# The first head's K split in three, its Q in two, and a new order of GpSimd's first copies, in an attention and two-MoE kernel

**Profiler page.** The page is one execution under the profiler, slowest core; times in us unless marked ns, Lnnn a source line. Parts: engine busy times, 40 slices in busy tenths (PEclk is TensorE's granted clock), DMA queues, the critical chain, the costliest instruction groups (busy, mean ns, idle before and its releaser), DMA issues.

```text
span 861.6 us, 14274 instructions
## 1 busy us (share of the span) xinstructions
PE 832.3 (97%) x4942; PEld 709.3 (82%) x4943; DVE 506.7 (59%) x819; ACT 379.5 (44%) x708; POOL 371.7 (43%) x338
## 2 busy tenths in 40 slices
PE   7999999999999979999999999999989999989996
PEld 7787878788779869898989989898978888868885
DVE  4776867767666666555564646565525632976235
ACT  2665656556544136152342516162552322865233
POOL 5767977877926564233241515133310211323112
PEclk9999999999999989999999999999999699999999
DMA  8644425243103010201111111101061161795310
GB/s 198 189 97 104 103 70 138 70 108 100 29 1 99 1 30 20 72 27 49 50 49 49 50 50 39 60 1 50 1 232 62 33 224 49 265 324 191 130 38 26
DMA packets 29878, 74.96 MB, mean 87 GB/s; under 512 B 3575, under 2 KB 3575, under 8 KB 29824
## 3 DMA queue, kind: packets, MB, share of 16 engines
q1 hardware_dynamic: 27424, 67.35, 25.9%
q0 software_dynamic: 2240, 6.30, 2.2%
q10 hardware_dynamic: 160, 0.59, 0.3%
HBM read 69.50 MB, written 5.77 MB: 87 GB/s over the span
## 4 chain that ended last, share of the span: by engine, by line
PE 83%; DVE 5%; DMA 4%; issue 2%; ACT 2%; POOL 2%; DVEq 0%; SPq 0%; POOLq 0%; ACTq 0%
PE L L615 20%; PE L L527 19%; PE ring L488 8%; PE scores L454 8%; PE L L754 7%; PE L L728 7%; PE ring L467 6%; PE L L512 2%; DVE negmax L995 2%; PE scores L476 1%; ACT a L787 1%; PE L L736 1%; DMA out<-o,destc 1%; PE PM L635 1%; DMA xr<-token_rows,sourcec 1%
## 5 line engine op out<-in xcount | busy, mean ns | idle before, releaser
L1521 POOL TENSOR_TENSOR hl<-rq,hh 128x288 fp32r<-128x288 f32 x84 | 70.6, 841 | 176.5 <-ACT hh L855 173.7
L615 PE MATMUL L<-w2dh,hh 128*128 128x512 f32 x288 | 113.7, 395 | 0.0
L615 PE MATMUL L<-w2dh,hl 128*128 128x512 f32 x288 | 112.9, 392 | 0.0
L615 PE MATMUL L<-w2dl,hh 128*128 128x512 f32 x288 | 112.8, 392 | 0.0
L1116 DVE SCALAR_TENSOR_TENSOR acc<-L,pw,acc 128x512 f32<-128x512 f32 x72 | 54.0, 750 | 99.4 <-PE L L615 99.2
L787 ACT ACTIVATE a<-scores,negmax 128x1152 f32<-128x1152 f32 x72 | 87.9, 1221 | 40.6 <-DVE negmax L995 40.6
L995 DVE TENSOR_REDUCE negmax<-scores 128x1 f32<-128x1152 f32 x72 | 97.0, 1349 | 1.7 <-PE scores L454 1.5
L454 PE MATMUL scores<-KT,QTh 128*128 128x384 f32 x240 | 82.9, 362 | 2.2 <-ACT a L787 1.7
L467 PE MATMUL ring<-ident,a 128*128 128x128 f32 x576 | 79.4, 276 | 2.9 <-DVE aT L1000 1.6
L467 PEld LDWEIGHTS ring<-ident,a 128*128 128x128 f32 x576 | 64.7, 141 | 15.8 <-issue 7.4
L527 PE MATMUL L<-xTh,wh 128*128 128x288 f32 x224 | 68.8, 307 | 4.8 <-DVE wl L958 4.6
(11 more groups left out here) (237 smaller groups left out, 1966.0 us busy)
## 6 DMA issues: line engine op xcount, KB each, us to landing
raw<-in_v SPq DMA_DIRECT2D x48, 512.0 KB, 6.1
rawK<-in_kT SPq DMA_DIRECT2D x32, 288.0 KB, 4.9
rawQ<-in_qT SPq DMA_DIRECT2D x30, 288.0 KB, 6.0
half<-in_w SPq DMA_DIRECT2D x16, 512.0 KB, 4.7
half<-in_w SPq DMA_DIRECT2D x8, 1024.0 KB, 5.3
V<-in_vr SPq DMA_DIRECT2D x16, 288.0 KB, 3.0
token_rows<-acc SPq DMA_DIRECT2D x9, 256.0 KB, 2.0
rawQ<-in_qT ACTq DMA_DIRECT2D x2, 288.0 KB, 5.0
```

Source lines behind the costliest of these rows:

```text
L615: last = pe.matmul(L2[tt % L2_BANKS][:], h[:, f, cols], w[:, f, :], start=(n == 0), stop=(n == 3 * FHT - 1))
L1521: pool.tensor_tensor(hl[:, f, cols], rq[i][:], hh[:, f, cols].bitcast(F32), ALU.subtract) \
```

**Old kernel.**

| what | value |
|---|---|
| time, median of 3 (lowest, highest) | 860.2 us (859.98, 860.45) |
| the profiled execution's own time | 863.37 us |
| span of its profile | 861.6 us |
| TensorE busy | 832.3 us (97%) |
| VectorE busy | 506.7 us (59%) |
| ScalarE busy | 379.5 us (44%) |
| GpSimd busy | 371.7 us (43%) |
| mean granted TensorE clock | 0.98 |
| bytes over the span | 74.96 MB, mean 87 GB/s |

**Task.**

```python
def _attn_ref(q, k, v):                      # 2 x 8 heads, 1152 rows, head dimension 64
    q_pool = q.reshape(B, H, S // 2, 2, D).mean(axis=3)
    scores = scale * np.matmul(q_pool, k.transpose(0, 1, 3, 2))
    scores = scores - np.max(scores, axis=-1, keepdims=True)
    attn = np.exp(scores)
    attn = attn / (np.sum(attn, axis=-1, keepdims=True) + 1e-09)
    return np.matmul(attn, v)

def _moe_ref(x, domain_probs, w1, w2):       # 1152 tokens of 512, 4 experts, hidden 1024
    p = domain_probs / (domain_probs.sum(-1, keepdims=True) + 1e-09)
    for e in range(E):
        out += p[:, e:e + 1] * (np.maximum(x @ w1[e], 0.0) @ w2[e])
    return out

def _moe2_ref(x, expert_emb, tau, w1, w2):   # 8 experts, one per token by the largest logit
    ...
    for e in range(E):
        h = np.maximum(x[mask] @ w1[e], 0.0)
        out[mask] = gate_w[mask, None] * (h @ w2[e])
    return out

# the whole: attention, then _moe_ref on its output, then _moe2_ref on that
```

**Patch.** The first head's K arrives in three pieces of 384 keys with a semaphore each, its Q in two pieces (256 and 320 query columns). K's high part is copied by ScalarE (pieces 0 and 2) and GpSimd (piece 1), and VectorE makes the low part piece by piece. The scores of tile 0 wait for each piece of K and for the first piece of Q only; those of tile 2 wait for the second piece of Q. ScalarE issues five transfers where it issued two, SyncE five where it issued two. The matmuls on `ident` go from 23 and 13 to 12 and 4. GpSimd's `share_x` becomes `share_k` and `share_q`, and for the first pair it runs K of head 0, the split of head 1's K, K of head 1 and then both Q copies. VectorE puts the second part of head 0's Q after the maximum of tile 0, and its low part after that of tile 1.

```diff
@@ -28,9 +28,9 @@
 LEAD = 3
 V_STEP = (5, TPP)
 N_STEP = {2: ((0, 0), (1, 2)), 3: ((2, 0), (3, 2)), 4: ((FULL, 0),)}
-WARM = 23
-WARM_LOADED = 13
-KCUT = SEQ // 2
+WARM = 12
+WARM_LOADED = 4
+QA = 2 * P
 Y_DONE = 4
 N_DONE = sum(len(blocks) for blocks in N_STEP.values())
 SC = 3
@@ -328,7 +328,7 @@
             j, k = g // TPP, g % TPP
             return N_STEP[k] if j and k in N_STEP else ()
 
-        names = """k_hi_right consts_in kq_in0 kq_in1 v_in0 v_in1 k_hi k_lo q_sum q_scaled q_hi q_lo kx_ready qx_ready s_ready max_ready
+        names = """k0_in0 k0_in1 k0_in2 k0_hi k0_lo qa_in qb_in qa_sum qa_hi qa_lo consts_in kq_in0 kq_in1 v_in0 v_in1 k_hi k_lo q_sum q_scaled q_hi q_lo kx_ready qx_ready s_ready max_ready
             exp_ready den_ready rinv_ready t_ready0 t_ready1 t_ready2 nb_ready a_out0 a_out1 a_out2 o_ready o_low o_high spread_ready y_ready pads_ready emb_in
             x_hi x_lo w1_hi w1_lo w2_hi w2_lo l1_ready h_hi l1_free l2_ready l2_free
             pool_step ident_ready emb_sq emb_sqrt emb_step en_t en_ready x1t_ready x1t_copied
@@ -388,7 +388,11 @@
             for w in (1, 2):
                 for d in range(DT):
                     sp.sem_inc(S[f"raw{w}_in{d}"], 16 * E1)
-            load_k(0, 0)
+            sp.sem_inc(S["kq_in0"], 64)
+            for c in range(SC):
+                keys = slice(c * SW, (c + 1) * SW)
+                for half in (slice(0, DH), slice(DH, P))[:1 if c == 0 else 2]:
+                    sp.dma_start(rawK[0][half, keys], kT[0][:, keys]).then_inc(S[f"k0_in{c}"], 16)
             load_kq(1, 1)
             load_v(0, 0)
             load_v(1, 1)
@@ -432,7 +436,11 @@
                 j, k = g // TPP, g % TPP
                 if g == XT and chunks[0] == 0:
                     pe.wait_ge(S["pads_ready"], 4)
-                if chunks[0] == 0 and (k == 0 or k == XT):
+                if g == 0:
+                    pe.wait_ge(S["qa_lo"], 1)
+                elif g == 2:
+                    pe.wait_ge(S["q_lo"], 1)
+                elif chunks[0] == 0 and (k == 0 or k == XT):
                     pe.wait_ge(S["k_lo"], 2 * j + (k == XT) + 1)
                     pe.wait_ge(S["q_lo"], 2 * j + (k == XT) + 1)
                 if chunks[0] == 0 and k == XT:
@@ -443,6 +451,10 @@
                 heads = ((0, X_COLS[0]), (1, X_COLS[1])) if k == XT else \
                     ((tile_head(k)[0], q_cols(*tile_head(k))),)
                 for c in chunks:
+                    if g == 0 and c < SC - 1:
+                        pe.wait_ge(S["k0_lo"], c + 1)
+                    elif g == 0:
+                        pe.wait_ge(S["k_lo"], 1)
                     keys = slice(c * SW, (c + 1) * SW)
                     terms = [(QTh[s][:, cols], KT[s]) for s, cols in heads]
                     if k == XT:
@@ -560,7 +572,7 @@
 
             for i in range(WARM):
                 pe.matmul(ring[1][:, 0:P], ident[:], ident[:], start=True, stop=True)
-            pe.wait_ge(S["kq_in0"], 64)
+            pe.wait_ge(S["k0_in0"], 32)
             for i in range(WARM_LOADED):
                 pe.matmul(ring[1][:, 0:P], ident[:], ident[:], start=True, stop=True)
             for g in range(LEAD):
@@ -766,9 +778,11 @@
             act.sem_inc(S["w1_hi"], DT * E1)
             act.sem_inc(S["w2_hi"], DT * E1)
 
-            for half in (slice(0, DH), slice(DH, P)):
-                act.dma_start(rawQ[0][half, :, :], qT[0].rearrange("d (f q) -> d f q", f=POOL)) \
-                    .then_inc(S["kq_in0"], 16)
+            act.dma_start(rawK[0][DH:P, 0:SW], kT[0][:, 0:SW]).then_inc(S["k0_in0"], 16)
+            for name, cols in (("qa_in", slice(0, QA)), ("qb_in", slice(QA, QS))):
+                for half in (slice(0, DH), slice(DH, P)):
+                    act.dma_start(rawQ[0][half, :, cols], qT[0].rearrange("d (f q) -> d f q", f=POOL)[:, :, cols]) \
+                        .then_inc(S[name], 16)
 
             def weights_hi(which, n, parts=range(DT)):
 
@@ -798,11 +812,15 @@
                     at_least(act, S["y_ready"], Y_DONE * j)
                 copy(o[s * DH:(s + 1) * DH, 0:HALF], bank(("V", j, s))[0:DH, 0:HALF]).then_inc(S["o_low"], 1)
 
-            act.wait_ge(S["kq_in0"], 64)
-            copy(KT[0][:, KCUT:SEQ], rawK[0][:, KCUT:SEQ]).then_inc(S["k_hi_right"], 1)
+            act.wait_ge(S["k0_in0"], 32)
+            copy(KT[0][:, 0:SW], rawK[0][:, 0:SW]).then_inc(S["k0_hi"], 1)
+            act.wait_ge(S["qa_sum"], 1)
+            copy(QTh[0][:, 0:QA], qs[:, 0:QA], scale=SCALE).then_inc(S["qa_hi"], 1)
+            act.wait_ge(S["k0_in2"], 32)
+            copy(KT[0][:, 2 * SW:SEQ], rawK[0][:, 2 * SW:SEQ]).then_inc(S["k0_hi"], 1)
+            exp_tile(0)
             act.wait_ge(S["q_sum"], 1)
-            copy(QTh[0][:, 0:QS], qs[:], scale=SCALE).then_inc(S["q_hi"], 1)
-            exp_tile(0)
+            copy(QTh[0][:, QA:QS], qs[:, QA:QS], scale=SCALE).then_inc(S["q_hi"], 1)
             exp_tile(1)
             act.wait_ge(S["q_sum"], 2)
             copy(QTh[1][:, XW:AW], qs[:], scale=SCALE).then_inc(S["q_hi"], 1)
@@ -1047,31 +1065,38 @@
                     tt_(y[:, cols].rearrange("p (i q) -> p i q", q=P), o[:, cols].rearrange("p (i q) -> p i q", q=P),
                         nb, ALU.mult).then_inc(S["y_ready"], 1)
 
-            def sum_q(s):
-                dve.wait_ge(S[f"kq_in{s}"], 64)
-                if s:
-                    dve.wait_ge(S["q_lo"], 1)
-                tt_(qs[:], rawQ[s][:, 0, :], rawQ[s][:, 1, :], ALU.add).then_inc(S["q_sum"], 1)
-
-            def low_q(s):
-                cols = slice(0, QS) if s == 0 else slice(XW, AW)
-                dve.wait_ge(S["q_hi"], s + 1)
-                dve.scalar_tensor_tensor(out=QTl[s][:, cols], in0=qs[:], scalar=SCALE, in1=QTh[s][:, cols].bitcast(F32),
-                                         op0=ALU.mult, op1=ALU.subtract).then_inc(S["q_lo"], 1)
+            def low_q(s, cols):
+                to = cols if s == 0 else slice(cols.start + XW, cols.stop + XW)
+                return dve.scalar_tensor_tensor(out=QTl[s][:, to], in0=qs[:, cols], scalar=SCALE,
+                                                in1=QTh[s][:, to].bitcast(F32), op0=ALU.mult, op1=ALU.subtract)
 
             dve.sem_inc(S["w1_lo"], DT * E1)
             dve.sem_inc(S["w2_lo"], DT * E1)
-            sum_q(0)
+            def first_low_k(c):
+                keys = slice(c * SW, (c + 1) * SW)
+                return tt_(KT[0][DH:P, keys], rawK[0][DH:P, keys], KT[0][DH:P, keys].bitcast(F32), ALU.subtract)
+
+            dve.wait_ge(S["qa_in"], 32)
+            tt_(qs[:, 0:QA], rawQ[0][:, 0, 0:QA], rawQ[0][:, 1, 0:QA], ALU.add).then_inc(S["qa_sum"], 1)
+            dve.wait_ge(S["k0_hi"], 1)
+            first_low_k(0).then_inc(S["k0_lo"], 1)
+            dve.wait_ge(S["qa_hi"], 1)
+            low_q(0, slice(0, QA)).then_inc(S["qa_lo"], 1)
             dve.wait_ge(S["k_hi"], 1)
-            tt_(KT[0][DH:P, 0:KCUT], rawK[0][DH:P, 0:KCUT], KT[0][DH:P, 0:KCUT].bitcast(F32), ALU.subtract)
-            dve.wait_ge(S["k_hi_right"], 1)
-            tt_(KT[0][DH:P, KCUT:SEQ], rawK[0][DH:P, KCUT:SEQ], KT[0][DH:P, KCUT:SEQ].bitcast(F32),
-                ALU.subtract).then_inc(S["k_lo"], 1)
-            low_q(0)
+            first_low_k(1).then_inc(S["k0_lo"], 1)
+            dve.wait_ge(S["k0_hi"], 2)
+            first_low_k(2).then_inc(S["k_lo"], 1)
             max_tile(0)
+            dve.wait_ge(S["qb_in"], 32)
+            tt_(qs[:, QA:QS], rawQ[0][:, 0, QA:QS], rawQ[0][:, 1, QA:QS], ALU.add).then_inc(S["q_sum"], 1)
             max_tile(1)
-            sum_q(1)
-            low_q(1)
+            dve.wait_ge(S["q_hi"], 1)
+            low_q(0, slice(QA, QS)).then_inc(S["q_lo"], 1)
+            dve.wait_ge(S["kq_in1"], 64)
+            dve.wait_ge(S["q_lo"], 1)
+            tt_(qs[:], rawQ[1][:, 0, :], rawQ[1][:, 1, :], ALU.add).then_inc(S["q_sum"], 1)
+            dve.wait_ge(S["q_hi"], 2)
+            low_q(1, slice(0, QS)).then_inc(S["q_lo"], 1)
 
             for g in range(TPP * PAIRS):
                 j, k = g // TPP, g % TPP
@@ -1382,18 +1407,25 @@
                 pool.tensor_tensor(QTl[s][:, cols], qs[:], QTh[s][:, cols].bitcast(F32), ALU.subtract) \
                     .then_inc(S["q_lo"], 1)
 
-            def share_x(n, s):
+            def share_k(n, s):
                 half = slice(s * DH, (s + 1) * DH)
                 at_least(pool, S["s_ready"], TPP * (n // 2 - 1) + XT + 1 if n > 1 else 0)
                 pool.wait_ge(S["k_lo"], n + 1)
-                if n != 1:
+                if n > 1:
                     pool.wait_ge(S["q_lo"], n + 1)
                 pool.tensor_copy(KX[half, :], rawK[s][half, :]).then_inc(S["kx_ready"], 1)
                 pool.wait_ge(S["kx_ready"], n + 1)
+
+            def share_q(n, s):
+                half = slice(s * DH, (s + 1) * DH)
                 pool.wait_ge(S["q_lo"], n + 1)
                 pool.tensor_copy(QX[half, half], QTl[s][half, FULL * P:QS] if s == 0 else QTl[s][half, XW:P]) \
```

(14 more changed lines are left out.)

**Forecast.** TensorE was taken as full from 30 us on, the wait for the whole first head as delaying the start. Tile 2's maximum 2.8 to 5.3 us earlier, taken as 3.8: 860.2 - 3.8 = 856.4 us, range 854.7 to 859.0.

**Outcome.** The edit hardly moved the run time (-0.35%).

| | before | after |
|---|---|---|
| time, median (lowest to highest), first measurement, 8 runs each | 860.09 us (857.84 to 862.17) | 857.51 us (855.81 to 859.14) |
| ratio, 95% interval | | 0.9965 (0.9949 to 0.9982) |
| span of the profile | 861.6 us | 855.2 us |
| time of the profiled execution | 863.37 us | 857.18 us |
| tile 0's maximum starts | 14.12 us | 10.58 us |

The change makes the kernel faster by 2.6 us, with an interval of 1.5 to 4.4 us. The two spans differ by 6.4 us, but the profiled execution of the kernel before was 3.3 us slower than its median; the median is what counts.

A forecast was written before the change was run, and what follows sets the result against it.

The forecast's parts named there:

- time won at the start: Ahead of the loop: time won should reach the end nearly whole, TensorE being busy 29.68 of 30 us from 30 us on.
- tile 2's maximum at 15 to 17.5 us: Last work ahead of the loop: starts at 15 to 17.5 us instead of 20.34, winning 2.8 to 5.3 us.
- the landing of K's last piece: Head 0's loads: K's last piece lands near 7.5 us, at 160 GB/s or more and equal sharing of two queues.
- tile 0's maximum at 9.0: First tile: after the last piece's copy, low part and matmuls, the maximum starts at 9 us, 5.1 us earlier.
- The two added steps for the second part of Q: On VectorE, between the maxima of tiles 0 and 2: second half of Q's sum and its low part add about 0.8 us.
- GpSimd's low part of head 1's K: Ahead of the loop: overlaps head 1's Q steps on VectorE as before, where the sum took 2.07 us.
- head 1's K and Q land: Head 1's loads: behind the same bytes as before, they land at about 13 us, and VectorE waits for them.
- The strongest way to the other side: Shorter rows slow transfers, head 1's operands come over 3 us later, tile 4 waits for GpSimd's split: 861.5 us.

**Why the prediction was right, and where it was not.**

The forecast was 3.8 us faster, 856.4 us, in a range of 854.7 to 859.0; the time is 857.51 us, 2.6 us faster. Direction and range came out, the latter partly by luck. The forecast took its 3.8 us from the start of tile 2's maximum, the last step ahead of the loop, and that step came only 1.5 us earlier. The other 1.1 us of the gain come from what the forecast did not have: TensorE's clock in some executions of the kernel before, or the part behind the attention, or both.

**The main cause.** The first head's K and Q, awaited as a whole before, are converted as their pieces land. The first conversion starts at 5.48 us instead of 9.11, and the maximum of tile 0 at 10.58 instead of 14.12. That is 3.54 us of gain, of which 2.02 are lost before the maximum of tile 2, and 1.54 reach the first product with V. From 30 us on TensorE is busy 29.7 of 30 us, and the difference is carried unchanged: 1.58 us after 285 us. The forecast said that time won at the start would reach the end nearly whole, and up to there it does.

**The step that missed: tile 2's maximum at 15 to 17.5 us.** It started at 18.82, where the 3.8 us taken stand for 16.5. Two terms were too small.

- The larger: the landing of K's last piece was put at 7.5 us and tile 0's maximum at 9.0. ScalarE's copy of that piece started at 8.76, and the maximum at 10.58, 1.6 us late. SyncE issued the piece before 4.5 us, but the transfers were already at their full rate (about 240 GB/s from 4 to 8 us, with Q and the next head's K in it), and the piece landed hardly before the whole head used to (9.1 us).
- The smaller: the way from tile 0's maximum to tile 2's took 8.24 us, about 0.7 more than the forecast's 16.5 and 9.0 leave. The two added steps for the second part of Q are 0.98 us together, where 0.8 was forecast. GpSimd's low part of head 1's K was expected to slow the Q steps of head 1 as much as before. Before, it slowed the sum (2.14 us, the low part 0.86). Now the sum took 1.51 and the low part 2.36, 0.87 us more for the two. With GpSimd's subtraction left out, the low part took 0.86 us, the way from tile 0's maximum to tile 2's fell to 6.75 us, and the kernel took 855.84 us, 1.7 less.

Why the low part is hit now: head 1's K and Q land at about 13.9 us, as the forecast roughly had it (13), but it is GpSimd that waits for them, 2.9 us. It ends its subtraction at 18.28 us, where it ended it at 18.18 before, so whatever VectorE wins ahead of it meets the same end. In the traces of the kernel before, of the changed one, and of the changed one without the subtraction, each of VectorE's sums and low parts of 576 columns that started while an instruction of GpSimd ran ended 0.60 to 0.62 us after that instruction, whether it was the subtraction or a copy: for example at 18.80 after 18.18, 18.89 after 18.28, 16.17 after 15.56.

The Trainium skill, in "SBUF — State Buffer", section "Who interferes with whom", says that a VectorE instruction with two SBUF inputs contends with a GpSimd instruction that reads SBUF. The two durations, 2.36 us beside the subtraction and 0.86 us without it, agree; and the maximum, which reads the scores alone, took 1.34 to 1.36 us in every trace.

**What made up for it, first candidate: TensorE's clock.** The forecast took the start of the kernel before from one trace, in which the granted clock stays at 1.00. In a second trace of the same kernel it is at 0.50 from 23.8 to 27.2 us, where TensorE is what the others wait for, and the first product with V comes at 35.38 us instead of 34.10. In both traces of the changed kernel it falls for 3.4 us between 14 and 19 us, behind 2.6 us of idle TensorE, while all wait for VectorE; the first product comes at 32.56 and 32.65 us. That this fall is free was shown by filling the idle stretches with unused matmuls: the clock stays at 1.00 and the first product comes at 32.76 us, in 857.27 us; counted from tile 0's maximum it is 22.0 us with the fall and without. That a fall is not free elsewhere was shown by filling the first stretch only: it then lasts from 20.2 to 27.0 us, the first product comes at 34.72 us and the time is 858.55. So the start is worth 1.5 us against an execution of the kernel before in which the clock holds, and 2.7 us against one in which it falls. How often each happens was not measured, so that this makes up the missing 1.1 us is not shown.

**Second candidate: the part behind the attention.** From the first dense expert's second layer to the end, the three traces of programs with the start of the kernel before (that kernel twice, and once with fewer unused matmuls) took 573.6, 575.0 and 576.1 us; the six with the changed start took 570.8 to 571.9 us and, where all engines wait for the whole head, 573.0. Even if all that a profiled execution was above its kernel's median (up to 3.3 us) is put there and taken off, the first three are at 572.4 to 573.5 and the six at 570.6 to 572.1. And the kernel with the first idle stretch filled has its first product with V at 34.72 us, later than the kernel before in one trace, and is still 1.7 us faster than that kernel. So about 1 us of the gain seems to lie behind the start. One piece of it was found: in the dense experts TensorE waits once for VectorE, so that a stretch of 238 us took 0.3 us longer, in all three traces and in none of the six. The instructions there are the same in both programs; what makes the difference stays open, and no experiment was made on it.

**Cutting the unused matmuls** from 36 to 16 is no gain by itself: in the kernel before, that edit alone left the clock at 0.50 from 7.9 to 21.5 us and took 861.89 us, 1.7 us more (ratio 1.0025, 1.0005 to 1.0045). In the changed kernel the scores begin at 7.77 us, right behind those matmuls, and the clock held until 14 us; what the 36 would do there was not tested.

**What stays open.** How the 3.54 us at tile 0 divide between early landing and finer steps is an estimate only. With all engines made to wait for the whole head, tile 0's maximum started at 14.36 us, with 1.28 us of a moved table load and about 0.98 us of half clock in it; 12.1 us without these would mean 1.5 us for the landing and 2.0 for the rest. The strongest way to the other side, late operands of head 1 that hold up tile 4, did not come: the last of them landed by 13.99 us, and GpSimd was done with them at 20.5 us, ahead of tile 4's scores at 21.88.

**What to carry to other kernels.**

A gain at the start of a kernel whose main engine is full afterwards is kept, but follow it to the point where that engine takes over: here 3.5 us at the first tile were 1.5 us there. When steps are moved in time, ask what another engine is doing in the new place, and when it ends: the same step of VectorE took 0.86 or 2.36 us depending on how much of GpSimd's instruction was still to run. When a start is shortened, look at the granted clock in more than one trace of each kernel: where it falls decides whether the fall costs 1.3 to 2 us or nothing. And when a measured gain is larger than the start explains, compare the rest of the two programs too, even where the change did not touch it.

**What the runs showed of the hardware.**

- The granted clock fell from 1.00 to 0.50 at or behind idle stretches of TensorE of 2.6 us (changed kernel, two traces) and 2.8 us (first stretch filled), and did not fall in the trace without GpSimd's subtraction, with the same 2.63 us of idle time. In the kernel before it fell in one trace of two, with no idle stretch above 1.8 us between 12 and 24 us. It stayed low for 3.4 to 13.7 us.
- The Trainium skill, in "TensorE: Matmul & The Clock Gate", section "What's actually happening", says that the point at which the clock rises behind a kernel's first matmuls varies from run to run. The two traces of the kernel before show that a later fall varies too: the same program, 1.00 from 22 to 30 us in one and 0.50 at 24 to 26 us in the other.
- VectorE's sum of 320 columns took 0.49 us alone and 2.75 us when GpSimd's subtraction of 64 x 1152 (2.62 us) ran beside it; it ended 0.35 us after the subtraction did.
- ScalarE's table load ran at 4.19 us, hidden behind the transfers, where its first activation had one wait ahead of it; with five waits in its place it ran at 9.12 us, after the landing, and its 1.28 us were added to the start.
- With the loads split, and about 240 GB/s moving from 4 to 8 us, ScalarE's copy of the last of K's three pieces started at 8.74 to 9.15 us in five traces, where the copies of the whole head started at 9.11 to 9.13: the split brought the first pieces early, and the last one hardly.
